# 448 bytes of padding ahead of the second half of the weights in a retention and two-layer feed-forward kernel

### Which function is being tuned?

```python
# q, k, v: (B=2, H=8, S=768, D=64)
for t in range(S):
    state = gamma * state + outer(k[:, :, t], v[:, :, t])   # per batch and head, D x D
    y[:, :, t] = scale * q[:, :, t] @ state
x = y as (1536 tokens, 512)
# layer 1: w_in (512, 2048), w_out (2048, 512)
h = x @ w_in
x = (maximum(h, 0) + log1p(exp(-abs(h)))) @ w_out
# layer 2: weights of the same shapes
h = x @ w_in
out = (h * clip(h + 3, 0, 6) / 6) @ w_out
```

### What was edited?

A tile of 112 float32 in each partition, which nothing reads or writes, is allocated behind `three`. Everything allocated after it moves up by 448 bytes in each partition: the retention buffers, and `w_hi_b` and `w_lo_b`, which go from 192 to 128 modulo 512 bytes. `w_hi_a`, `w_lo_a`, `x_hi`, `x_lo`, `g_hi` and `g_lo` begin at 128 modulo 512 bytes, before and after.

```diff
@@ -96,6 +96,7 @@
         g_lo = sb("g_lo", [P, 2, TB], F32R)
         one = sb("one", [P, 1])
         three = sb("three", [P, 1])
+        sb("gap", [P, 112])
         psum = ctx.enter_context(nc.psum_tensor("psum", [P, 8, BANK], F32))
```

### What did one profiled run look like?

How to read it: one execution, slowest core, us unless ns; L and a number is a source line. 1 busy time by engine, 2 the same in 40 slices (tenths; PEclk the granted TensorE clock), 3 DMA queues, 4 the chain that set the end, 5 groups by cost and what they waited for, 6 DMA issues and landing times.

```text
span 593.8 us, 7967 instructions
## 1 busy us (share of the span) xinstructions
PE 583.0 (98%) x2864; PEld 478.6 (81%) x2864; DVE 250.8 (42%) x394; ACT 177.8 (30%) x259; POOL 32.7 (6%) x32
## 2 busy tenths in 40 slices
PE   7989999999999999999999999999999999999997
PEld 6978788888888888888888888888888888888886
DVE  2677654542533232565464733232433331433321
ACT  1112655432633322656543410110310110311112
POOL 2746000000000000000000000000000000000000
PEclk8999999999999999999999999999999999999999
DMA  8984223210000000023223000000100000100001
GB/s 299 301 303 167 85 104 107 85 57 0 0 0 0 0 0 0 6 100 106 96 81 106 1 0 0 0 0 0 71 0 0 0 0 0 71 0 0 0 0 71
DMA packets 11961, 32.89 MB, mean 55 GB/s; under 512 B 1456, under 2 KB 1456, under 8 KB 11952
## 3 DMA queue, kind: packets, MB, share of 16 engines
q1 hardware_dynamic: 11952, 32.78, 16.0%
HBM read 29.63 MB, written 3.15 MB: 55 GB/s over the span
## 4 chain that ended last, share of the span: by engine, by line
PE 94%; issue 2%; POOL 1%; ACT 1%; DMA 1%; DVE 0%; SPq 0%; POOLq 0%
PE psum L559 29%; PE psum L561 29%; PE psum L560 29%; PE psum L545 2%; PE psum L525 2%; PE psum L535 1%; PE psum L501 1%; POOL k_dec L318 1%; DMA table<-table_in 1%; POOL q_dec L314 0%; ACT lin L365 0%; DVE g L456 0%; ACT lin L363 0%; ACT lin L361 0%; SPq L253 0%
## 5 line engine op out<-in xcount | busy, mean ns | idle before, releaser
L369 ACT ACTIVATE lin<-psum,three 128x512 f32<-128x512 f32 x48 | 33.1, 689 | 221.2 <-PE psum L561 221.0
L456 DVE SCALAR_TENSOR_TENSOR g<-psum,lin 128x512 f32<-128x512 f32 x48 | 33.1, 691 | 132.5 <-ACT lin L365 132.5
L460 DVE SCALAR_TENSOR_TENSOR g<-lin,psum 128x512 f32<-128x512 f32 x48 | 33.0, 687 | 114.9 <-ACT lin L369 114.9
L559 PE MATMUL psum<-x_hi,w_hi_a 128*128 x192 | 75.2, 391 | 0.9 <-issue 0.5
L559 PE MATMUL psum<-x_hi,w_hi_b 128*128 x192 | 75.9, 396 | 0.0
L560 PE MATMUL psum<-x_lo,w_hi_b 128*128 x192 | 75.9, 396 | 0.0
L559 PE MATMUL psum<-g_hi,w_hi_b 128*128 128x512 f32 x192 | 75.9, 396 | 0.0
L560 PE MATMUL psum<-g_lo,w_hi_b 128*128 128x512 f32 x192 | 75.9, 396 | 0.0
L561 PE MATMUL psum<-g_hi,w_lo_b 128*128 128x512 f32 x192 | 75.9, 395 | 0.0
L561 PE MATMUL psum<-x_hi,w_lo_b 128*128 x192 | 75.9, 395 | 0.0
L561 PE MATMUL psum<-g_hi,w_lo_a 128*128 128x512 f32 x192 | 74.8, 390 | 0.0
(11 more groups left out here) (46 smaller groups left out, 674.4 us busy)
## 6 DMA issues: line engine op xcount, KB each, us to landing
stage<-weights_in SPq DMA_DIRECT2D x32, 512.0 KB, 3.3
qk<-qk_in SPq DMA_DIRECT2D x24, 256.0 KB, 5.0
kv<-kv_in SPq DMA_DIRECT2D x10, 512.0 KB, 6.5
out_t<-stage SPq DMA_DIRECT2D x12, 256.0 KB, 2.2
table<-table_in SPq DMA_DIRECT2D x1, 512.0 KB, 6.6
kv<-kv_in SPq DMA_DIRECT2D x2, 256.0 KB, 4.1
table<-table_in SPq DMA_DIRECT2D x1, 256.0 KB, 6.9
table<-table_in SPq DMA_DIRECT2D x1, 6.0 KB, 3.7
```

Source lines behind the costliest of these rows:

```text
L369: act.activation(lin[:, buf, :], hidden[buf], ACT.Relu, bias=three[:, 0:1]).then_inc(lin_ready, 1)
L456: dve.scalar_tensor_tensor(out=g32[:, buf, :], in0=hidden[buf], scalar=0.0, in1=lin[:, buf, :], op0=ALU.max, op1=ALU.add).then_inc(hidden_ ...
L460: dve.scalar_tensor_tensor(out=g32[:, buf, :], in0=lin[:, buf, :], scalar=6.0, in1=hidden[buf], op0=ALU.min, op1=ALU.mult).then_inc(hidden ...
L559: pe.matmul(to, w[0], x[0], start=start, stop=False)
```

### How long did it take before?

| | us |
|---|---|
| median of 3 runs | 596.14 |
| lowest and highest | 595.76, 597.7 |
| the profiled execution | 595.62 |
| its span in the profile | 593.8 |
| matmuls L559, L560, L561 of the feed-forward layers in the chain that ended last, each | 29% of the span |
| idle before `lin` (L369, ScalarE), 48 times, waiting for TensorE | 221.2 |
| retention matmuls in that chain (L501, L525, L535, L545) | 1%, 2%, 1%, 2% of the span |
| mean DMA rate over the span | 55 GB/s |
| mean granted TensorE clock | 0.997 of full speed |

### What was expected?

The prediction took TensorE to bound the kernel, busy 583.0 of 593.8 us. Closer spacing of the second half's matmuls gave 596.1 - 7.6 = 588.5 us, range 587.0 to 595.9 us.

### Did it help?

The kernel now needs 1.4% less time.

The changed kernel took 588.54 us (median of 4 runs, 587.36 to 589.81), the kernel before 596.76 us (median of 4, 595.76 to 597.7): a ratio of 0.9863, with a 95% interval of 0.9835 to 0.9891. The time is within 0.1 us of the 588.5 us predicted. Part of that is luck: the forecast took 7.6 us off 596.1, the median of the three runs then known, and what came is 8.2 us off 596.76.

A forecast was written before the change was run, and what follows sets the result against it.

The forecast's parts named there:

- TensorE bounds the kernel, so what comes off the spacing comes off the end: Whole kernel: TensorE is busy 583.0 of 593.8 us, so time saved between matmuls of the two products shortens the run.
- Half of the matmuls lose 6 to 7 ns each, 7 to 8 us: Feed-forward products: the 1152 of 2304 matmuls using the second half of the weights save 7 to 8 us together.
- The remainder is the cause, since a 512-byte row meets one more boundary: Second half of the weights: starting at 192, not 128, modulo 512 bytes makes its matmuls take 233, not 227 ns.
- The main rival: Second half of the weights: distance or place in memory makes it slow, so time stays at 596 us; chance 0.20.
- Half a microsecond either way for the retention stage: Retention stage: its buffers move by the same 448 bytes, allowed to gain or lose half a microsecond.
- the rival by which the new remainder slows the retention matmuls too: Retention stage: place makes the 7 ns, and the new remainder costs 544 matmuls 7 ns each, for 600 us; chance 0.04.

### Why the time came out as predicted, and the reason did not

**The main cause.** How closely the matmuls follow each other depends on where the weights stand against the moving tensors (`x_hi`, `x_lo`, `g_hi`, `g_lo`), modulo 256 bytes. Before, the second half of the weights stood 64 bytes above the moving tensors and its matmuls took 233 ns from start to start; the change brought the difference to 0 and them to 227 ns, 8.2 us in all (596.76 to 588.54 us). With weights and moving tensors all put at 192 modulo 512 bytes, the stretch from the first feed-forward matmul to the end of the span, called the feed-forward stretch here, took 526.95 us, the change's 526.96, where it was 534.9 before. All pairs that the runs covered, with the mean spacing, a twelfth of the time from one group of twelve matmuls (`to_hidden` or `to_model`) to the next:

| weights, moving tensors (modulo 512 bytes) | difference modulo 256 | ns per matmul |
|---|---|---|
| 128, 128 (the change; first half before) | 0 | 226.7 |
| 192, 192 | 0 | 226.7 |
| 384, 128 | 0 | 226.7 |
| 192, 128 (second half before; also the first half, moved) | 64 | 233.3 |
| 256, 128 | 128 | 232.4 |
| 128, 192 | 192 | 228.9 |
| 64, 128 | 192 | 228.9 |

**"TensorE bounds the kernel, so what comes off the spacing comes off the end": right.** It is busy 98% of the span before and after. The feed-forward stretch shortened by 8.0 us in the profiled executions, and the medians by 8.2 us.

**"Half of the matmuls lose 6 to 7 ns each, 7 to 8 us": right.** The term was read from the profile of before as the distance between neighbouring starts with each half of the weights, 2.72 against 2.80 us for twelve. The second half came back at 6.6 ns for each of 1152, 7.7 us; most of what the feed-forward stretch lost beyond that came from 17 groups of twelve with the first half that followed directly on the second half, and fell from 2.75 to 2.72 us. This was safe because the two stretches differed in the addresses alone, and the change was to make them alike. The agreement of 588.54 with the forecast of 588.5 us is closer than the sum deserved: the drop was 8.2 us and not 7.6, and the median before, 596.1 us from three runs, came to 596.76 with a fourth, so the two misses cancelled.

**"The remainder is the cause, since a 512-byte row meets one more boundary": wrong in its mechanism.** The second half of the weights began at 192 modulo 512 bytes and the first at 128, and this alone was taken for the cause, as an inference that no row shows alone. With the second half put at 256, on a boundary of 128 and of 256 bytes, its matmuls still took 232.4 ns and the kernel 596.04 us. With weights at 192, off any boundary of 128 bytes, they took 227 ns as soon as the moving tensors were at 192 as well. The remainder of the weights alone decides nothing. The forecast held because the change happens to give both operands one remainder, and in this step that was luck: by the same reasoning a pad of 64 bytes, which puts the second half at 256, would have been thought as good, and it gains nothing.

**The main rival, "the distance or place in the memory makes the second half slow, and the time stays at 596 us": wrong.** With the first half alone moved from 128 to 192 the kernel took 604.03 us, and the first half then also 2.80 us for twelve. So a half that stood low in the memory and came first in the order of the slices was as slow, once its remainder differed.

**"Half a microsecond either way for the retention stage": not a matter of the change.** With the pad ahead of the weights alone, and the retention buffers left in place, the kernel took 589.01 us against 588.54, and the feed-forward layers began at 59.58 us against 59.64. So the rival by which the new remainder slows the retention matmuls too, for 600 us, did not come either. Among all the kernels that start lay between 58.87 us and 61.85 us, the latter in a kernel whose retention buffers had the same remainders as before. In that one the granted clock was 0.50 between 35 and 40 us, the lower of the two levels (1.2 GHz), after a stretch of 5 us in which TensorE was busy 2.86 us; the kernel before held 2.4 GHz there, after one with 2.37 us busy, having had its low stretch earlier (mean 0.89 in the first 15 us). The three profiled executions with a mean clock of 0.77 between 30 and 45 us began the feed-forward layers at 60.9 to 61.9 us, the five with 0.89 in one stretch of 15 us at 58.9 to 60.4 us. Sixteen runs of the kernel before alone ranged from 595.18 to 598.27 us, so single times differ by up to 3 us without any pad. Whether a pad has a part in where the clock falls was not tested; the feed-forward stretch leaves that out and is the better gauge.

**Left open.** Which part of the chip makes the difference count is not shown. The loads of weights took 188 ns on the mean in both kernels, and they run while the matmul ahead streams its moving tensor, so a meeting of the two reads is the natural guess; no run measured one without the other. The Trainium skill, page "TensorE: Matmul & The Clock Gate", section "Step-by-step: what each phase is for", says that TensorE has two independent read ports and that loading the next weights takes no bandwidth from the running matmul. The runs do not show whether or where they meet, but they do show that the two addresses are not independent in time: 227 to 233 ns by their difference alone. Nor is the spacing even within a group at a difference of 192: with weights at 128 and moving tensors at 192 the distances behind the three passes of a product were 225.8, 229.2 and 231.7 ns on the mean, with weights at 64 and moving tensors at 128 some 228.7, 230.3 and 227.8 ns, and both come to 228.9; what shares it out so is not known. The Trainium skill gives, in the same section, 215.7 ns as measured from one matmul of 512 columns to the next; no matmul stream here came below 226.7 ns on the average of twelve. Whether something is still to be had between those two numbers was not tried.

### What carries over to other kernels?

When matmuls with freshly loaded weights follow each other without idle time, compare their spacing by tensor: groups of the same shape that differ by a few nanoseconds point to addresses, and a pad of some bytes tests it at no cost. Here float32r weights and moving tensors whose start addresses agree modulo 256 bytes were the fast pairs; a small scratch tile ahead of a large one is enough to break that, as `one` and `three` do here, which stand between `g_lo` at 128 and the second half of the weights at 192. And a forecast read from two stretches of one kernel can be exact to a tenth of a percent while its mechanism is wrong, so test the mechanism before using it elsewhere.

### What was unexpected of the hardware?

- The spacing depends on the difference of two addresses and not on the alignment of either: 226.7 ns at 0 modulo 256, 233.3 at 64, 232.4 at 128, 228.9 at 192.
- It is not symmetric: weights 64 bytes above the moving tensors cost 6.5 ns a matmul (all weights at 192, moving tensors at 128: 541.9 us from the first feed-forward matmul to the end, against 527.0), 64 bytes below them 2.1 ns (all weights at 128, moving tensors at 192: 531.9 us).
- The penalty shows in the idle time between loads and in the matmuls' spacing, while the loads keep their length: 187 to 188 ns on the mean in every kernel, 188 ns for one group before and after, with 8.7 us idle ahead of its 192 loads before and 7.5 us after.
- A slow half slows its neighbour: 17 groups of twelve with the first half took 2.75 us in place of 2.72 where they followed directly on the second half.
